# Another order of the first batch's steps in a fused attention and gated-MLP kernel

### What does this kernel compute?

```
# B, H, S, D = 4, 8, 768, 48; x: (4, 768, 384), d_ff = 1024
for t in range(S):                                   # gated linear attention
    state = alpha[:, :, t, :, None] * state + einsum('bhd,bhe->bhde', k[:, :, t], v[:, :, t])
    y[:, :, t] = einsum('bhd,bhde->bhe', q[:, :, t], state)
x = y.transpose(0, 2, 1, 3).reshape(B, S, H * D)
h = gelu_tanh(x @ w_in); u, v = halves of h          # phase 1
v_n = (v - mean(v)) / sqrt(var(v) + 1e-6) * g_ln
v_s = einsum('ts,bsd->btd', w_sg, v_n) + b_sg[None, :, None]
x = x + (u * v_s) @ w_out
mixed = real(fft(fft(x, axis=1), axis=2))            # phase 2
n = x + mixed
out = n + relu(layernorm(n) @ w_ch1) @ w_ch2
```

### Which lines change?

The four lists for batch 0 are given in another order, and `FIRST_ROLLED` names v 2 instead of v 3. Every step stays on its engine and does what it did. In GpSimd's list v 0 now stands first, and "sum" 2 and "sum" 3 both ahead of v 1. The warm-up matmuls, which are tied to the scores of chunk 0 and the outs of chunks 0 and 1, stay where they were in those steps.

```diff
--- before.py
+++ after.py
@@ -71,28 +71,28 @@
 
 
 FIRST_DVE = ([("prep", 0), ("query", 0), ("prep", 1), ("scores", 0), ("query", 1), ("prep", 2)]
-             + [("scores", 1), ("query", 2), ("prep", 3), ("query", 3), ("scores", 2), ("split", 0)]
-             + [("x", 0), ("split", 1), ("scores", 3), ("prep", 4), ("x", 1), ("query", 4), ("out", 3)]
-             + [("x", 2), ("scores", 4), ("carry", 4), ("prep", 5), ("out", 4), ("query", 5), ("carry", 5)]
-             + [("v", 0), ("next prep", 0), ("x", 3), ("scores", 5), ("v", 1), ("x", 4), ("v", 2)]
-             + [("next query", 0), ("v", 3), ("x", 5), ("next scores", 0), ("v", 4), ("v", 5), ("split", 5)]
-             + [("v end", 0), ("v end", 1)])
-FIRST_ACT = ([("scores", 0), ("decay", 1), ("out", 0), ("scores", 1), ("scores", 2), ("decay", 2)]
-             + [("out", 1), ("scores", 3), ("split", 0), ("split", 1), ("x", 0), ("decay", 3), ("out", 2)]
-             + [("x", 1), ("split", 2), ("neg", 2), ("x", 2), ("v", 0), ("scores", 4), ("out", 3), ("x", 3)]
-             + [("u", 2), ("out", 4), ("v", 1), ("u", 4), ("scores", 5), ("x", 4), ("v", 2), ("out", 5)]
-             + [("split", 3), ("v", 3), ("neg", 3), ("next scores", 0), ("x", 5), ("split", 4), ("v", 4)]
-             + [("neg", 4), ("u", 6), ("v", 5), ("u", 0), ("split", 5), ("u", 3), ("u", 5), ("v end", 0)]
-             + [("u", 1), ("v end", 1), ("u", 7)])
-FIRST_POOL = ([("sum", 2), ("v", 0), ("v", 1), ("v", 2), ("sum", 3), ("v", 3), ("sum", 4), ("v", 4)]
+             + [("scores", 1), ("query", 2), ("x", 0), ("split", 0), ("prep", 3), ("scores", 2)]
+             + [("query", 3), ("split", 1), ("x", 1), ("prep", 4), ("scores", 3), ("query", 4), ("prep", 5)]
+             + [("x", 2), ("query", 5), ("out", 3), ("carry", 4), ("scores", 4), ("scores", 5), ("out", 4)]
+             + [("carry", 5), ("x", 3), ("v", 0), ("next prep", 0), ("x", 4), ("v", 1), ("next query", 0)]
+             + [("v", 2), ("x", 5), ("v", 3), ("v", 4), ("next scores", 0), ("v", 5), ("v end", 0)]
+             + [("v end", 1), ("split", 5)])
+FIRST_ACT = ([("scores", 0), ("out", 0), ("decay", 1), ("scores", 1), ("x", 0), ("split", 0)]
+             + [("decay", 2), ("out", 1), ("scores", 2), ("split", 1), ("v", 0), ("x", 1), ("scores", 3)]
+             + [("out", 2), ("split", 2), ("decay", 3), ("v", 1), ("x", 2), ("out", 3), ("scores", 4)]
+             + [("u", 4), ("neg", 2), ("u", 2), ("x", 3), ("scores", 5), ("out", 4), ("split", 3), ("x", 4)]
+             + [("out", 5), ("neg", 3), ("v", 2), ("split", 4), ("x", 5), ("v", 3), ("neg", 4), ("v", 4)]
+             + [("u", 0), ("v", 5), ("split", 5), ("u", 6), ("v end", 0), ("u", 7), ("v end", 1), ("u", 3)]
+             + [("next scores", 0), ("u", 5), ("u", 1)])
+FIRST_POOL = ([("v", 0), ("sum", 2), ("sum", 3), ("v", 1), ("v", 2), ("v", 3), ("sum", 4), ("v", 4)]
               + [("v", 5)])
-FIRST_PE = ([("scores", 0), ("out", 0), ("scores", 1), ("out", 1), ("scores", 2), ("scores", 3)]
-            + [("x", 0), ("out", 2), ("x", 1), ("v", 0), ("out", 3), ("x", 2), ("scores", 4), ("u", 2)]
-            + [("x", 3), ("out", 4), ("v", 1), ("scores", 5), ("u", 4), ("x", 4), ("v", 2), ("out", 5)]
-            + [("v", 3), ("x", 5), ("u", 6), ("next scores", 0), ("v", 4), ("u", 0), ("v", 5), ("u", 3)]
-            + [("u", 5), ("u", 1), ("u", 7)])
+FIRST_PE = ([("scores", 0), ("out", 0), ("x", 0), ("scores", 1), ("out", 1), ("scores", 2), ("v", 0)]
+            + [("x", 1), ("out", 2), ("scores", 3), ("v", 1), ("x", 2), ("out", 3), ("scores", 4)]
+            + [("u", 4), ("x", 3), ("scores", 5), ("u", 2), ("out", 4), ("out", 5), ("x", 4), ("v", 2)]
+            + [("v", 3), ("v", 4), ("x", 5), ("next scores", 0), ("v", 5), ("u", 0), ("u", 6), ("u", 7)]
+            + [("u", 3), ("u", 5), ("u", 1)])
 FIRST_PRODUCTS = [step for step in FIRST_PE if step[0] in ("u", "v")]
-FIRST_ROLLED = FIRST_PRODUCTS.index(("v", 3))
+FIRST_ROLLED = FIRST_PRODUCTS.index(("v", 2))
 FIRST_U = [i for step, i in FIRST_PRODUCTS if step == "u"]
```

### What does the profiler show before the change?

How to read it: one execution, slowest core, us unless ns; L and a number is a source line. 1 busy time by engine, 2 the same in 40 slices (tenths; PEclk the granted TensorE clock), 3 DMA queues, 4 the chain that set the end, 5 groups by cost and what they waited for, 6 DMA issues and landing times.

```text
span 708.9 us, 13451 instructions
## 1 busy us (share of the span) xinstructions
PE 698.5 (99%) x5572; PEld 667.2 (94%) x5572; DVE 446.5 (63%) x859; ACT 204.3 (29%) x390; POOL 80.9 (11%) x125
## 2 busy tenths in 40 slices
PE   7999999999999999999999999999999999999998
PEld 6789999899998999989999999999999999999998
DVE  7997887996768967669587746381634726331212
ACT  2647111341114411144336222232221322222111
POOL 1022000120002100051211203001300201000000
PEclk9999999999999999999999999999999999999999
DMA  9757223322222131071346312012300200000000
GB/s 287 224 140 185 83 71 97 122 52 81 72 84 85 52 101 52 35 214 44 113 124 210 103 35 79 1 37 65 89 24 33 59 8 33 0 35 1 15 19 34
DMA packets 21358, 56.69 MB, mean 80 GB/s; under 512 B 2404, under 2 KB 14824, under 8 KB 21304
## 3 DMA queue, kind: packets, MB, share of 16 engines
q1 hardware_dynamic: 18104, 44.53, 20.3%
q0 software_dynamic: 3056, 11.26, 6.3%
q10 hardware_dynamic: 144, 0.13, 0.1%
HBM read 46.45 MB, written 9.46 MB: 79 GB/s over the span
## 4 chain that ended last, share of the span: by engine, by line
PE 92%; DVE 5%; DMA 2%; issue 1%; ACT 0%; SPq 0%; DVEq 0%; ACTq 0%
PE bank L1218 79%; PE bank L1251 3%; PE bank L1288 3%; PE bank L1283 2%; PE bank L1320 1%; PE bank L1438 1%; PE bank L1273 1%; PE bank L1239 1%; PE bank L1452 1%; DMA raw_weights_a<-in_w_second 1%; DVE u_kept L1178 1%; DMA decay_k_q<-in_akq 1%; DVE fwd L965 1%; DVE fwd_b L965 1%; DVE rev_b L953 1%
## 5 line engine op out<-in xcount | busy, mean ns | idle before, releaser
L1218 PE MATMUL bank<-ut_hi,w_c 128*128 128x384 f32 x576 | 162.8, 338 | 0.3 <-DVE hidden_lo L1165 0.3
L1165 DVE SCALAR_TENSOR_TENSOR hidden_lo<-bank,hidden_hi 128x384 fp32r<-128x384 f32 x96 | 53.4, 556 | 158.2 <-ACT hidden_hi L885 157.7
L1218 PEld LDWEIGHTS bank<-ut_hi,w_c 128*128 128x128 f32 x576 | 105.4, 188 | 1.2 <-DVE hidden_lo L1165 0.7
L885 ACT ACTIVATE hidden_hi<-bank 128x384 fp32r<-128x384 f32 x96 | 47.2, 492 | 199.5 <-PE bank L1218 199.2
L1218 PE MATMUL bank<-w_c_hi,hidden_hi 128*128 128x384 f32 x288 | 96.7, 336 | 0.5 <-DVE u_kept L1178 0.5
L1218 PE MATMUL bank<-ut_lo,w_c 128*128 128x384 f32 x288 | 96.3, 334 | 0.0
L1218 PE MATMUL bank<-w_c_hi,hidden_lo 128*128 128x384 f32 x288 | 96.3, 334 | 0.0
L1218 PE MATMUL bank<-w_c_lo,hidden_hi 128*128 128x384 f32 x288 | 96.2, 334 | 0.0
L1218 PE MATMUL bank<-w_sg_hi,vn_hi 128*128 128x384 f32 x192 | 66.2, 345 | 0.0
L1218 PE MATMUL bank<-w_sg_hi,vn_lo 128*128 128x384 f32 x192 | 64.2, 334 | 0.0
L1218 PE MATMUL bank<-w_sg_lo,vn_hi 128*128 128x384 f32 x192 | 64.2, 334 | 0.0
(11 more groups left out here) (200 smaller groups left out, 1333.2 us busy)
## 6 DMA issues: line engine op xcount, KB each, us to landing
decay_k_q<-in_akq SPq DMA_DIRECT2D x19, 673.8 KB, 5.0
x_scratch<-x_half SPq DMA_DIRECT2D x8, 579.0 KB, 4.6
out_tiles<-u_kept SPq DMA_DIRECT2D x24, 192.0 KB, 2.0
values<-in_v SPq DMA_DIRECT2D x18, 192.0 KB, 5.1
x_quarters<-x_scratch SPq DMA_DIRECT2D x16, 168.9 KB, 3.2
raw_first_a<-in_w_first SPq DMA_DIRECT2D x3, 768.0 KB, 11.4
raw_first_b<-in_w_first SPq DMA_DIRECT2D x3, 768.0 KB, 4.7
raw_weights_b<-in_w_second SPq DMA_DIRECT2D x3, 768.0 KB, 5.3
```

The lines of the kernel that those rows point to most:

```text
L885: nc.scalar.activation(hid[0][:, i % 4, :], HB[i % 2][:, 0:HS], ACT.Relu).then_inc(hhi_done, 1)
L1165: nc.vector.scalar_tensor_tensor(out=hid[1][:, i % 4, :], in0=HB[i % 2][:, 0:HS], scalar=0.0, in1=f32(hid[0][:, i % 4, :]), op0=ALU.max, o ...
L1218: ins = nc.tensor.matmul(dst, a, c, start=start and n == 0, stop=stop and n == len(passes) - 1)
```

### How fast was the old version?

| what | value |
|---|---|
| time, median of 3 runs | 710.98 us (709.78 to 711.03) |
| profiled execution | 710.78 us, span 708.9 us |
| TensorE (PE) busy | 698.5 us, 99% of the span |
| VectorE (DVE) busy | 446.5 us, 63% |
| ScalarE (ACT) busy | 204.3 us, 29% |
| GpSimd (POOL) busy | 80.9 us, 11% |
| chain that ended last | PE 92%, DVE 5%, DMA 2%, issue 1% |

### What was expected?

TensorE was taken to bind over the whole span, the new order giving back only its losses in the first 70 us: 2.2 + 1.7 - 1.3 = 2.6 us less, 708.4 us, range 706.6 to 710.7 us.

### What happened to the run time?

About level: a run takes 0.31% less time than it did.

| | kernel before | kernel after |
|---|---|---|
| median, first comparison, 20 runs each | 710.42 us | 708.05 us |
| median, second comparison, 29 and 5 runs | 710.88 us | 707.35 us |
| ratio of the first | | 0.9969 (0.9961 to 0.9976) |
| ratio of the second | | 0.9952 (0.9939 to 0.9965) |
| profiled execution and its span | 710.78 us, 708.9 us | first 709.63 us, 707.8 us; second 708.03 us, 706.2 us |

What follows compares the result with a forecast made beforehand.

Steps and rivals of the forecast that it cites:

- 2.2 us of removed waits: TensorE's waits before the transposes of chunk 3's keys (1.05 us) and chunk 4's transposes of y (1.11 us) go.
- 1.7 us of a removed fall of the clock: After the first wait the clock is 0.50 and 0.65 for 2 us each; removing this gains about 1.0 + 0.7 us.
- 1.3 us of a new wait: Before u 4, VectorE does prep 5 and x 2, about 2.5 us, while TensorE has only 1.2 us of score products.
- VectorE free for the first weight piece's low half about 4 us earlier: With x 0 and split 0 ahead of prep 3, VectorE is free near 21.7 us; v 0 fills the hole.
- I expect the fall of the clock to go: With v 0 right behind scores 2, TensorE's half-speed stretch of 4 us after the first wait should vanish.
- a fall elsewhere: Clock falls from scores 4 to scores 5, 4 us at half speed, waits doubled: about 712.5 us; slower by over 0.2%: 0.10.
- The rest of the weights and the last split end in time: Later weight pieces and the last split end before s 0 asks for them, so the gain should reach the end whole.

### Why was the prediction right, and which steps of it missed?

The forecast was 708.4 us (706.6 to 710.7), faster; the kernel took 708.05 us beside 710.42 us, ratio 0.9969 (0.9961 to 0.9976), and 707.35 us beside 710.88 us in the second comparison. The forecast sum was 2.6 us, made of 2.2 us of removed waits and 1.7 us of a removed fall of the clock, less 1.3 us of a new wait.

**The main cause.** The new order lets VectorE finish what TensorE needs next before TensorE comes to it, and it takes both halves of the order to do so. With everything up to the first product with w_in in the new order and the rest in the old one, the ratio was 0.9992 (0.9982 to 1.0002); with the rest new and the start old it was 1.0003 (0.9989 to 1.0017). Together they brought 0.31%, and the first product behind the reordered part started at 67.61 us instead of 70.58 us in the profile at full clock (2.64 us earlier, counted from TensorE's first score products, which stand ahead of the change). VectorE is busy 9.4 to 9.8 of every 10 us from 10 to 40 us in both orders, so there TensorE's time is lost wherever its next step needs something that VectorE has yet to do. The new start puts the low half of the first weight piece on VectorE at 19.57 us instead of 25.28 us, and so gives TensorE a product to do while VectorE prepares chunk 3. The new rest puts chunk 1's product with w_in and an early u product between the scores of chunks 3, 4 and 5, and puts the low half of chunk 3's x ahead of statistics and of batch 1's first scans. With one half missing, TensorE comes to some step too early and waits there: 1.34 and 1.08 us for queries and 1.12 us for chunk 3's low half with the new start alone, 0.94 us for chunk 1's low half with the new rest alone, and 2.51 us for the same when warm-up matmuls also kept TensorE's clock up to that place. The clock has a share in the need for the new start that stays open: with the new rest and those matmuls the four runs at a mean clock of 1.000 took 709.32 to 709.75 us, and the eight at a lower one 710.84 to 713.11 us, beside 711.27 us for the kernel before. One part can be had alone: moving just VectorE's low half of chunk 3's x ahead in the old order gave 0.9980 (0.9969 to 0.9990).

**The waits of 1.05 us ahead of the transposes of chunk 3's keys and of 1.11 us ahead of chunk 4's transposes of y go: right.** Both start without idle time in both profiles of the new order.

**VectorE free for the first weight piece's low half about 4 us earlier, near 21.7 us, so that the first product with w_in fills the wait of 1.05 us: right in effect, wrong in its time.** The low half starts at 19.57 us, 5.7 us earlier than before, and ends at 21.32 us; the product starts at 21.46 us, 0.1 us behind the scores. The forecast's own time would not have filled the wait: 25.28 less 4 is 21.3, not 21.7, and a low half of 1.75 us begun at 21.7 us ends near 23.4 us, while the wait before ended at 22.73 us.

**A new wait of about 1.3 us ahead of the early u product (u 4), since VectorE does prep 5 first: right in place and cause.** It was 1.18 us in the profile with full clock. It is absent from the other one, where TensorE began chunk 4's score products almost 4 us later, at 38.16 instead of 34.29 us, and then found VectorE done.

**1.7 us for the clock: the term that was wrong.** The profile before shows two windows at 0.50 and 0.65, and the prediction booked that loss as a gain of its own. Four warm-up matmuls run in the wait of 1.05 us, in the old order, kept the clock at 1.00 and moved the first product behind the reordered part by 0.14 us, with a ratio of 0.9996 (0.9987 to 1.0005). And of the kernel before itself 13 runs with a mean clock of 1.000 have a median of 710.88 us, and 22 runs with 0.998, that of the profiled one, a median of 710.91 us. Half speed had only filled time that TensorE otherwise waits for VectorE: 0.40 and 1.08 us of waits appeared at 33 and 35 us. Moreover the fall is not in every execution of this start. Without this term the sum is 0.9 us, so that its closeness to the 2.4 us measured is in part luck: the sum came out since the new order also supplies TensorE in the stretch behind that wait, which the prediction did not name. Compared at full clock, TensorE has no work of its own for 5.24 us from 10 to 50 us in the old order (4.21 us idle, 1.03 us of warm-up matmuls) and for 2.44 us in the new one, 2.8 us less. From the same windows the account beside the profile before is this: TensorE idle for 3.72 us before and 2.44 us after, so 1.28 us less, where the forecast had 2.2 - 1.3 = 0.9; with 1.7 us less at half speed that is 2.98 us, and the first product behind the reordered part moved by 2.97 us, of which 0.33 us was there before any changed step. So 1.7 us is true as a difference between two timelines and false as the price of a cause.

**"I expect the fall of the clock to go": right for the usual run only.** 18 of 20 runs of the kernel after had a mean clock of 0.999 or 1.000. In two it was 0.995, and the profiled one of them shows a fall from 14 to 22 us that took 3.4 us, behind waits of 1.51 and 0.60 us, the first of which goes back to a late transfer of chunk 1's keys. The prediction named a fall elsewhere as the way to a slower time, but looked for it between the scores of chunks 4 and 5, at 34 to 40 us; it came ahead of that, where the new order stands 0.60 us for y of chunk 0. That run took 709.63 us, still below the median before; the other one took 711.63 us, above it. So such a run can lose the whole gain. The 712.5 us that the prediction gave for this case does not follow from its terms: 708.4 us with 4 us of products at half speed and 1.3 us more of waits is 711.7 us if the stretch lasts 4 us, and 713.7 us if it takes 4 us more.

**The rest of the weights and the last split end in time: right.** The last accumulating transfer is started at 56.79 us, and the spatial step begins at 67.61 us right behind the matmuls ahead of it, without a wait.

The Trainium skill, "TensorE: Matmul & The Clock Gate", section "What's actually happening", says that the clock gate's watch on TensorE's activity is free-running and does not start over with a kernel, so that one and the same kernel can show more or fewer matmuls at the low clock from run to run. The traces agree that it varies: with the same start of the order and a wait of 1.05 us that ends at 22.4 to 22.7 us, the clock fell in two profiles and stayed at 1.00 in a third. No run here shows the reason.

### What carries over to other kernels?

Before you book a stretch of half-speed TensorE as a gain, ask what the engine would do with the time: if the engine that feeds it is busy for 95% of the stretch, TensorE may only come early to its next wait. Two engines that alternate as the later one need their orders changed together; test each half alone before you drop either. Where every run comes with its mean clock, compare the runs of one kernel at different clocks: this prices a fall without any new kernel. For a gain of 0.3% take two profiles of the same kernel, as one disturbed run here hid more than half of it, and compare a milestone behind the changed part, counted from one ahead of it, rather than the span.

### What did the runs show of the hardware?

The granted clock of TensorE fell behind waits that are short one by one: 1.05 and 0.35 us, with a busy time of 0.92 us in the 2 us from 22 to 24 us ahead of it; or a single wait of 2.51 us; or 1.51 and 0.60 us near each other. Behind the first of these patterns it fell in two of three profiles. It did not fall behind a single wait of 1.34 us (new start with the old rest) or of 1.18 us (second profile of the new order), so the length of one wait does not tell.

The first transfers of a launch do not take the same time in each run. Chunk 2's decays, keys and queries, 673.8 KB, took 9.4 us from issue to landing in the profile before, 11.3 us in the first profile of the new order and 8.6 us in the second; chunk 1's took 6.6, 8.1 and 6.1 us. Nothing about them was changed. While they last the DMA share stands at 0.98 to 1.08 (6 to 18 us, second profile of the new order), and VectorE's first step on chunk 1 started at 9.77 us in the first of the two and at 8.54 us in the second.
